# Attention sums with the channels on the partitions, in a fused attention and two-expert-layer kernel

### Which function is being tuned?

```python
def _attn_ref(r, k, v, w, u):
    B, H, S, D = r.shape
    state = np.zeros((B, H, D, D), dtype=np.float32)
    y = np.zeros_like(r)
    for t in range(S):
        kt, vt, rt, wt = (k[:, :, t], v[:, :, t], r[:, :, t], w[:, :, t])
        cur = np.einsum('bhd,bhe->bhde', u[None] * kt, vt)
        y[:, :, t] = np.einsum('bhd,bhde->bhe', rt, state + cur)
        state = wt[:, :, :, None] * state + np.einsum('bhd,bhe->bhde', kt, vt)
    return y
...
x = attn_out.transpose(0, 2, 1, 3).reshape(B * S, H * D)
x = _moe_ref(x=x, **moe_kwargs)          # logits = x @ w_gate + modality_bias[modality_id]; top 1 of 8 experts
return _moe2_ref(x=x, **moe2_kwargs)     # logits = x @ w_gate; top 1 of 8 experts, with a capacity
```

### What does the change do?

The masked sums are turned round: v (padded to 64 channels a head) is the stationary operand and A the moving one, so that the sums come out with channels on the partitions, 128 positions as columns; so do the state products, with the states stationary and Q moving. The bonus becomes a diagonal that ScalarE writes into A, and the mask a predicated copy of the scores over it. ScalarE takes the sums from PSUM, and one more product per chunk, with an identity beside the gate's weights, turns them into 96 output columns and 8 logits; ScalarE takes these too. The appended columns of v, its transposed copy and their loads go. Loads of decays, r and k cover all 128 rows. During the attention two experts are loaded in halves of a matrix instead of three in whole ones; experts 2 and 3 follow after the last group. Cut to its core:

```diff
             def load_w(g):
-                for rows in halves:
-                    sp.dma_start(wt[g % 2][rows, :], wseg[g, rows, :]).then_inc(w_loaded_in[g % 2], 16)
+                sp.dma_start(wt[g % 2][:, :], wseg[g]).then_inc(w_loaded_in[g % 2], 16)
 
             def load_rk(g):
-                for rows in halves:
-                    sp.dma_start(rkt[g % 2][rows, :, :], rk_in[g, rows, :, :]).then_inc(rk_loaded[g % 2], 16)
+                sp.dma_start(rkt[g % 2][:, :, :], rk_in[g]).then_inc(rk_loaded[g % 2], 16)
 
             def load_v(g):
                 sp.dma_start(vt[g % 2][:, :, :, :], v_in[g]).then_inc(v_loaded[g % 2], 16)
 
-            def load_vT(g):
-                sp.dma_start(vT[g % 2][:, :], vT_in[g]).then_inc(vT_loaded[g % 2], 16)
-
             def store_x(i):
 
-                sp.wait_ge(yy_evac, 4 * i + 4)
+                sp.wait_ge(rows_evac, 4 * i + 4)
                 pairs = GB // 2
                 b, q = divmod(i, pairs)
                 sp.dma_start(x_dram[0].rearrange("(b c p) (a n) -> b a p c n", b=B, p=P, n=2 * HD)[b, q],
                              out_pair[i % 2][:].rearrange("p c a n -> p c (a n)")).then_inc(x_stored, 16)
 
...
+                    sp.wait_ge(sums_filled, 2 * g + 2)
                     load_v(g + 2)
...
-                if g % 2:
-                    store_x(g // 2)
-                if g < 2 * (NSLOT - 1):
-                    n, part = divmod(g, 2)
-                    w_s, w_v = ((w1s, w1_v), (w2s, w2_v))[part]
-                    sp.dma_start(w_s[:, n], w_v[0][n]).then_inc(w_first, 16)
+                if g % 2 == 0 and g:
+                    store_x(g // 2 - 1)
+
+                n, part = divmod(g, 4)
+                near = slice(KF // 2 * (part % 2), KF // 2 * (part % 2) + KF // 2)
+                cols = slice(FH * (part % 2), FH * (part % 2) + FH)
+                if part < 2:
+                    sp.dma_start(w1s[:, n, :, cols], w1_v[0][n][:, :, cols]).then_inc(w_first[n], 16)
+                else:
+                    sp.dma_start(w2s[:, n, near, :], w2_v[0][n][:, near, :]).then_inc(w_first[n], 16)
+            store_x(NG // 2 - 1)
+            for n in range(NG // 4, NSLOT - 1):
+                sp.dma_start(w1s[:, n], w1_v[0][n]).then_inc(w_first[n], 32)
+                sp.dma_start(w2s[:, n], w2_v[0][n]).then_inc(w_first[n], 32)
             load_expert(sp, NSLOT - 1)
+
             def relay(n):
 
                 if n < NSLOT - 1:
-                    sp.wait_ge(w_first, 32 * (NSLOT - 1))
+                    sp.wait_ge(w_first[n], 64)
...
+            pool.wait_ge(ident_set, 1)
+            nc.gpsimd.tensor_copy(rows_gate[:, :, 0:HD].rearrange("p q (h e) -> p q h e", h=2),
+                                  ident[:].rearrange("p (h e) -> p h e", h=2)[:, :, 0:D].unsqueeze(1)
+                                  .to_broadcast([P, GB, 2, D])).then_inc(picks_set, 1)
...
-            def small_columns(g):
-
-                act.wait_ge(small_filled, g + 1)
+            def bonus(g, f):
+
+                if f == 0:
+                    act.wait_ge(bonus_filled, g + 1)
+                    nc.scalar.activation(C[:].rearrange("t c h -> t (c h)"),
+                                         bank[5][:, CC:CC + UW * CH].rearrange("t (c n) -> t c n", c=CH)[:, :, 0:2],
+                                         ACT.Copy).then_inc(c_evac, 1)
+                    if g == 0:
+                        act.wait_ge(ident_set, 1)
+                    act.wait_ge(c_evac, g + 1)
                 if g:
-                    if g > 1:
-                        act.wait_ge(cv_ready, g - 1)
-                    nc.scalar.activation(C[:].rearrange("t c h -> t (c h)"), small_ps[:, CC:CC + 2 * CH], ACT.Copy
-                                         ).then_inc(c_evac, 1)
-                if g < NG:
-                    act.wait_ge(v_loaded[g % 2], 16 * (g // 2) + 16)
-                    nc.scalar.activation(vt[g % 2][:, :, :, D:DV],
-                                         small_ps[:, VW:VW + 2 * E * CH].rearrange("t (c h e) -> t c h e", c=CH, h=2),
-                                         ACT.Copy).then_inc(vw_evac, 1)
-
-            def bonus(g):
-
-                act.wait_ge(c_evac, g + 1)
+
+                    act.wait_ge(sums_filled, 2 * (g - 1) + f + 1)
+                for c in range(CF):
+                    for hh in range(2):
+                        ins = nc.scalar.activation(A[:, f, hh, c, :], ident[:], ACT.Copy,
+                                                   scale=C[:, CF * f + c, hh:hh + 1])
+                ins.then_inc(diag_set, 1)
+
+            def sums_out(g, f):
+
+                act.wait_ge(sums_filled, 2 * g + f + 1)
                 if g:
-                    act.wait_ge(yy_evac, 2 * g)
-                for c in range(CH):
-                    for hh in range(2):
-                        ins = nc.scalar.activation(Cv[:, c, hh, :], vt[g % 2][:, c, hh, :], ACT.Copy,
-                                                   scale=C[:, c, hh:hh + 1])
-                ins.then_inc(cv_ready, 1)
+                    act.wait_ge(rows_filled, 2 * (g - 1) + f + 1)
+                nc.scalar.activation(sums[f][:], yy_ps[f][:, 0:CF * P], ACT.Copy).then_inc(sums_evac, 1)
+
+            def rows_out(g, f):
+
+                b, q = divmod(g, GB)
+                i = g // 2
+                if f == 0 and i >= 2:
+                    act.wait_ge(x_stored, 16 * (i - 1))
+                act.wait_ge(rows_filled, 2 * g + f + 1)
+                chunks = slice(CF * f, CF * f + CF)
+                rows = yy_ps[f][:, 0:CF * DG].rearrange("t (c n) -> t c n", c=CF)
+                nc.scalar.activation(out_pair[i % 2][:, chunks, g % 2, :], rows[:, :, 0:HD], ACT.Copy)
+                nc.scalar.activation(lg_part[:, b, chunks, :, q], rows[:, :, HD:DG], ACT.Copy).then_inc(rows_evac, 1)
 
             def spread_decay(g):
 
@@ -497,17 +516,24 @@
                     act.wait_ge(state_ready, g)
                 else:
                     act.wait_ge(zeros_set, 1)
-                nc.scalar.activation(decay[:, :, 1:CH], step_decay[:].unsqueeze(1).to_broadcast([P, DV, CH - 1]), ACT.Copy
+                nc.scalar.activation(decay[:, :, 1:CH], step_decay[:].unsqueeze(1).to_broadcast([P, D, CH - 1]), ACT.Copy
                                      ).then_inc(decay_ready, 1)
 
-            small_columns(0)
             spread_decay(0)
             for g in range(NG):
+                bonus(g, 0)
                 key_rows(g)
-                small_columns(g + 1)
-                bonus(g)
+                bonus(g, 1)
+                if g:
+                    sums_out(g - 1, 1)
+                    rows_out(g - 1, 0)
+                    rows_out(g - 1, 1)
                 if g + 1 < NG:
                     spread_decay(g + 1)
+                sums_out(g, 0)
+            sums_out(NG - 1, 1)
+            rows_out(NG - 1, 0)
+            rows_out(NG - 1, 1)
...
-                pe.wait_ge(qk_ready, 3 * g + 1)
-
-                pe.wait_ge(vw_evac, g + 1)
+                pe.wait_ge(qk_ready, 3 * g + 2)
+
                 if g:
-                    pe.wait_ge(c_evac, g)
+                    pe.wait_ge(kt_evac, g)
                     pe.wait_ge(state_ready, g)
                 for c in range(CH - 1):
                     dst = kt_ps[:, c * P:(c + 1) * P] if c < 4 else nw_ps[:, KT4:KT4 + P]
@@ -623,7 +648,7 @@
 
             def scores(g):
 
-                pe.wait_ge(qk_ready, 3 * g + 2)
+                pe.wait_ge(qk_ready, 3 * g + 3)
                 for f in range(2):
                     if g:
                         pe.wait_ge(sc_masked, 2 * (g - 1) + f + 1)
@@ -637,63 +662,79 @@
             def increments(g):
 
                 pe.wait_ge(kt_evac, g + 1)
+                pe.wait_ge(v_loaded[g % 2], 16 * (g // 2) + 16)
                 for c in range(CH - 1):
                     for hh in range(2):
-                        cols = nw_ps[HALF * hh:HALF * hh + HALF, 0:DV * CH].rearrange("d (e c) -> d e c", c=CH)
+                        cols = nw_ps[HALF * hh:HALF * hh + HALF, 0:D * CH].rearrange("d (e c) -> d e c", c=CH)
                         ins = nc.tensor.matmul(cols[:, :, c + 1], KT[:, c, HALF * hh:HALF * hh + HALF],
-                                               vt[g % 2][:, c, hh, :], start=True, stop=True)
+                                               vt[g % 2][:, c, hh, 0:D], start=True, stop=True)
                 ins.then_inc(new_filled, 1)
 
-            def small_columns(g):
-
+            def bonus(g):
+
+                pe.wait_ge(qk_ready, 3 * g + 1)
                 if g:
-                    pe.wait_ge(kt_evac, g)
-                    pe.wait_ge(qk_ready, 3 * g)
-                    for c in range(CH):
-                        ins = nc.tensor.matmul(small_ps[:, CC + 2 * c:CC + 2 * c + 2], rk[(g - 1) % 2][:, c, :],
-                                               usel[:, (g - 1) % GB, :], start=True, stop=True)
-                if g < NG:
```

(152 more changed lines are left out.)

53 lines of the change are left out of this document (26 added, 27 removed).

### What did one profiled run look like?

How to read it: one execution, slowest core, us unless ns; L and a number is a source line. 1 busy time by engine, 2 the same in 40 slices (tenths; PEclk the granted TensorE clock), 3 DMA queues, 4 the chain that set the end, 5 groups by cost and what they waited for, 6 DMA issues and landing times.

```text
span 498.0 us, 8967 instructions
## 1 busy us (share of the span) xinstructions
PE 458.4 (92%) x2739; PEld 397.3 (80%) x2739; DVE 379.2 (76%) x548; ACT 310.8 (62%) x516; POOL 125.1 (25%) x151
## 2 busy tenths in 40 slices
PE   6999999996969999999999992779999999999992
PEld 3899999996548888888888881469888988898882
DVE  7778887865758878888787852588989898989880
ACT  1332213332248888888888840169899989998970
POOL 4000000000032532222223210034444544454440
PEclk8767766775779999999999996979999999999997
DMA  8586988832644110577511003576686786210000
GB/s 296 99 233 209 273 247 247 226 115 64 237 159 143 33 51 25 163 261 252 174 48 32 28 16 86 190 248 217 257 260 211 264 274 224 85 29 33 26 16 4
DMA packets 38498, 75.40 MB, mean 151 GB/s; under 512 B 7076, under 2 KB 26622, under 8 KB 38480
## 3 DMA queue, kind: packets, MB, share of 16 engines
q1 hardware_dynamic: 32832, 65.58, 41.9%
q0 software_dynamic: 4096, 9.55, 5.7%
q10 hardware_dynamic: 1552, 0.05, 0.2%
HBM read 70.02 MB, written 8.31 MB: 157 GB/s over the span
## 4 chain that ended last, share of the span: by engine, by line
PE 76%; DMA 9%; DVE 7%; issue 3%; SPq 1%; ACT 1%; DVEq 0%; ACTq 0%; POOL 0%; POOLq 0%
PE bank L789 18%; PE bank L755 17%; PE bank L794 8%; PE bank L766 8%; PE bank L773 6%; PE bank L671 5%; PE bank L676 3%; DMA xrow<-x_rows,gidx 2%; PE bank L728 2%; DMA wt<-in_w_dram 2%; PE bank L742 2%; DMA w1s<-in_moe_w_dram 2%; PE bank L633 1%; PE bank L658 1%; DMA w2s<-in_moe_w_dram 1%
## 5 line engine op out<-in xcount | busy, mean ns | idle before, releaser
L1108 DVE TENSOR_TENSOR w_parts<-w1s,w_parts 128x1536 fp32r<-128x1536 f32 x60 | 105.4, 1760 | 46.8 <-ACT w_parts L537 46.8
L1116 DVE TENSOR_TENSOR w_parts<-w2s,w_parts 128x768 fp32r<-128x768 f32 x120 | 107.8, 957 | 0.0
L537 ACT ACTIVATE w_parts<-w1s 128x1536 fp32r x60 | 88.7, 1482 | 21.6 <-SPq L327 12.7
L755 PE MATMUL bank<-w_parts,xT_hi 128*128 128x512 f32 x360 | 99.5, 407 | 2.1 <-ACT xT_hi L551 2.1
L789 PE MATMUL bank<-w_parts,hT_hi 128*128 128x384 f32 x480 | 96.1, 341 | 0.6
L544 ACT ACTIVATE w_parts<-w2s 128x768 fp32r x120 | 94.6, 838 | 2.6
L789 PEld LDWEIGHTS bank<-w_parts,hT_hi 128*128 128x128 f32 x480 | 82.4, 188 | 7.3 <-issue 7.3
L755 PEld LDWEIGHTS bank<-w_parts,xT_hi 128*128 128x128 f32 x360 | 68.6, 195 | 15.3 <-issue 1.8
L402 POOL COPY gidx<-tok 128x1 int32 (+1 forms) x34 | 20.0, 590 | 205.5 <-DVE tok L1098 147.2
L766 PE MATMUL bank<-w_parts,xT_lo 128*128 128x512 f32 x180 | 53.5, 406 | 0.0
L794 PE MATMUL bank<-w_parts,hT_lo 128*128 128x384 f32 x240 | 51.2, 334 | 0.0
(11 more groups left out here) (135 smaller groups left out, 538.6 us busy)
## 6 DMA issues: line engine op xcount, KB each, us to landing
w1s<-in_moe_w_dram SPq DMA_DIRECT2D x16, 1536.0 KB, 6.7
w2s<-in_moe_w_dram SPq DMA_DIRECT2D x16, 1536.0 KB, 7.3
rkt<-in_rk_dram SPq DMA_DIRECT2D x12, 288.0 KB
vt<-in_v_dram SPq DMA_DIRECT2D x8, 336.0 KB, 3.7
vT<-in_vT_dram SPq DMA_DIRECT2D x8, 288.0 KB, 10.0
x_rows<-out_pair SPq DMA_DIRECT2D x4, 576.0 KB, 4.4
wt<-in_w_dram SPq DMA_DIRECT2D x12, 146.4 KB
rkt<-in_rk_dram SPq DMA_DIRECT2D x2, 768.0 KB
```

The costliest lines, as they stand in the source:

```text
L537: nc.scalar.activation(w1c[:, HI, :, cols], w1s[:, bass.ds(s, 1), :, cols].rearrange("p a k n -> p (a k) n"), ACT.Copy).then_inc(w1_hi[m], 1)
L755: nc.tensor.matmul(h_ps[f][:], xT[HI][:, q, :], w1c[:, z, q, cols], start=(q == 0 and z == HI), stop=False)
L1108: nc.vector.tensor_tensor(w1c[:, LO, :, cols], w1s[:, bass.ds(s, 1), :, cols].rearrange("p a k n -> p (a k) n"), w1c[:, HI, :, cols].bitca ...
L1116: nc.vector.tensor_tensor(w2c[:, LO, ks, :].rearrange("p k n -> p (k n)"), w2s[:, bass.ds(s, 1), ks, :].rearrange("p a k n -> p (a k n)"), ...
```

### How long did it take before?

| what | before |
| --- | --- |
| median of 3 runs | 505.73 us |
| the profiled execution: its own time / its span | 500.48 us / 498.0 us |
| PE, DVE, ACT busy over the span | 92%, 76%, 62% |
| last row addition of the attention ends in the chain | 120.72 us |
| 37 to 88 us: row additions L929, L931 on DVE | 3.7 us x8, 1.9 us x8 |
| 37 to 88 us: masks L901 on DVE, mean of one | 538 ns x16 |
| 37 to 88 us: state scans L913 on DVE, mean of one | 841 ns x6 |
| longest DMA piece of the chain in the attention | 10.73 us, wt |

### Faster or slower?

Run time went down by 5.3%.

The changed kernel takes 478.95 us, the median of 4 runs (475.08 to 480.46), against 506.06 us before; the ratio is 0.947, with a 95% interval of 0.940 to 0.954. The forecast was 491.5 us, so the gain is about twice the forecast one. Some executions fall in a slower state: the ratios leave them out, the medians do not, and the profiles of the last two kernels in the table of experiments are of such executions. The profiled execution after took 479.27 us with a span of 477.5 us, 20.5 us less than the 498.0 us of before; the profiled execution before was quicker than every timed run of its kernel, so about 6 of the 27 us lie in executions that no trace shows.

What follows compares the result with a forecast made beforehand. TensorE was taken to bound the attention: per group 9.1 us out, 6.6 in, 2.5 net, less 0.7 new waiting leaves 1.8, eight times 14 us; start and end about cancel. Forecast 491.5 us, range 482 to 501.

Steps and rivals of the forecast that it cites:

- The turned products: Attention, per group: masked sums from 4.7 to 1.8 us, state products from 2.7 to 1.5 us, priced by the scores.
- The products that turn the sums into rows: Attention, per group: 12 new full-array records with 104 moving columns, about 0.27 us each, adding 3.2 us.
- the forecast's 11.7: Attention group length: one group every 13.5 us before, with 1.8 us less per group left after new waiting.
- The turned sums: Attention, per group: masked sums with v stationary take 1.8 us instead of 4.7, the 20 state records 1.5 us.
- the 14 us of the whole forecast: Attention stage: 1.8 us saved per group, eight times, gives 14 us.
- New waiting: Attention, per group: one chain through three engines and banks shared by sums and rows add 0.7 us of waiting.
- the forecast's slow case: Attention: copies cost double, ScalarE's chain paces groups at 14 us, experts delay first gather; 512 us; chance of slower 0.05.
- Start and end: Attention's end about 1.5 us longer by the last evacuations, its start about as much shorter.
- The loads: Attention: fewer expert bytes relieve the load standing in the chain there; no size given.

Runs made afterwards that it cites:

- the last two kernels in the table of experiments: The kernel before with the new load order and shape alone, ratio 0.990; and with those loads plus repeated columns of the small products, ratio 0.963.

### Why the forecast had the direction right and the size wrong

**The main cause.** The attention was bound by TensorE, and the change both shortens its products and lets it run them at the high clock, until the waits for ScalarE's diagonals bound the group instead. A group went from 13.4 us at a mean clock of 0.70 to a steady 10.44 us at 1.0, with 9.24 us of busy TensorE in it. At the low clock the same changed group has 16.3 us of TensorE. The old group's products, 13.2 us of busy TensorE as they ran, come to at most 10.6 us at the high clock. So an estimate from these traces is: of the 3.0 us that a steady group lost, the clock is worth about 2.6 us and the shorter work 1.4 us (10.6 less 9.2), and 1.0 us came back as new waiting.

The clock's part was also tested apart from the work's. With the old products kept and the small ones only widened, 2 to 20 and 16 to 64 moving columns, the old kernel took 0.970 of its time (0.964 to 0.977), at mean clocks of 0.895 to 0.927 where the old kernel had 0.861 to 0.890. TensorE had more columns to move and no product less, so the shorter time is the clock's. These 3.0% are somewhat over half of the 5.3% of the whole change.

**The step that failed: one price for each product, whatever the clock.** The forecast took all its durations from a stage with a mean clock of 0.70, as if that were a property of the stage. It was a mean of two levels that alternated within each group: 1.00 from 69.8 to 72.4 us, 0.50 from 72.8 to 82.8 us, with TensorE busy through both. So the prices were mixed. The turned products were priced by the old scores, 1.8 us for 24 records, and 80 of 96 of those ran at the high level. What they replace, masked sums at 4.7 us and state products at 2.7, had run mostly at the low one. The products that turn the sums into rows were priced by the old state products, at the low level, 3.2 us; they measured 2.82 us at the low clock and 1.53 us at the high one. In all TensorE was to lose 2.5 us a group; a steady group lost 4.0 (13.2 less 9.2), of which 1.4 is less work at equal clock. The range ended at 482 us because no case in it had a changed clock. When the changed kernel's profiled execution had a low clock in part of its groups (bonus back at 2 columns, mean 0.77), they took 11.75 us in the mean, close to the forecast's 11.7.

**The turned sums.** The forecast took the masked sums at 1.8 us and the states at 1.5 us a group. In the changed kernel they measured 1.9 and 1.7 from 37 to 88 us, where the clock was mostly high. That this term came out is owed to the clock that the forecast left out: at the low one the same products take 3.0 and 2.55 us. With these two turned in the old kernel and all else left, at a clock of 0.76, they took 2.5 us a group each; the spacing of the groups fell by 1.1 us, from 13.43 to 12.34, where the forecast had counted 4.1 us for them. The attention ended 14.6 us earlier there, which is like the 14 us of the whole forecast by chance, since only 7.6 of them lie between the groups. The Trainium skill, TensorEngine Tiling (Array Packing), Performance Considerations, names this swap of the stationary and the moving operand when the moving one has at most 64 columns, with column tiling; the trace agrees for the sums, which moved 56 columns before: at the high clock twelve records on half the columns, 128 moving, take 0.81 us, and twelve of the old form on the full array, 56 moving, took 1.28 to 1.37 us in the widened old kernel.

**New waiting.** The forecast put it at 0.7 us a group. At the high clock TensorE waits 1.2 us (10.44 less 9.24), and 0.2 us of that was there before, so it is 1.0. It comes by ScalarE, as was said: with the diagonals written for the first group only, the steady group fell from 10.44 to 8.9 us. The predicated copies, which the forecast's slow case had at double the price of the old masks, took 579 ns each against 538.

**Start and end.** Both were missed, and together they are a third of what the attention gained in the profiled executions: its end came 21.6 us earlier, 14.8 of it between the groups, 3.2 at the start and 3.7 behind the last key transposes. The 14.8 us look like the forecast's 14 us, eight times 1.8, but by luck: the first two distances between groups, 13.1 and 12.6 us, lay mostly at the low clock, and a steady group gained 3.0 us. At the start 1.5 us was forecast; the first key transposes came at 10.35 us instead of 13.51. In the five profiles of the changed kernel and its variants they came at 10.3 to 10.5 us, and in the five of the old kernel and its variants at 11.0 to 14.3 us, so the change gains something there, and how much varies with the execution. The end was forecast 1.5 us longer: from the last key transposes to the first reduction of the logits it was 14.9 us and is 11.2 us. The clock of the last group's products was 0.64 and is 1.00, and VectorE prepares the routing's bias while it waits for the last evacuations, 1.7 us that stood behind them before. Of the 21.6 us, 2.4 us went again ahead of the first expert: the first gather's piece in the chain took 7.08 us, before 4.27 us, with the loads of the third and fourth expert still running. That those loads lengthened it was not tested.

**The loads.** They were said to relieve the chain. With their new shape and order alone the old kernel took 0.990 of its time (0.980 to 0.999): at most a small part, and perhaps none.

**What stays open.** The profiled executions differ by 21 us and the medians by 27. Timed executions of the kernel before had mean clocks of 0.861 to 0.890 and its profiled one 0.892, so the clock is the likely place, but there is no trace of them. What exactly makes the clock fall was not found, nor which part of the change keeps it up: the turned sums, the wide bonus and the missing gate products were not all tested one by one. It fell where TensorE ran or had just run products of few moving columns, or had just waited, and rose in or behind products with 104 or 128 moving columns. But doubling the 104-column products or the scores kept it up, and narrowing the bonus alone showed no loss in time. The Trainium skill, TensorE: Matmul & The Clock Gate, What's actually happening, says that the gate follows how busy the engine has been; here TensorE was busy 2.60 of 2.60 us ahead of a fall, by its records, so a busy share of 100% in the profile was no surety for the high clock.

### What carries over to other kernels?

Before a forecast takes durations from a stage, look at the granted clock in windows of a microsecond or less, not of 25: a mean of 0.70 may be two levels, and every product then has two prices. Price what goes and what comes at the same level, and give the time at both. When TensorE seems fully busy at a mean clock well below 1, ask first what would keep the clock up; turning the narrow products so that the long side moves, alone, shortened them and raised the mean clock from 0.70 to 0.76 here. An engine that takes work over (here ScalarE, from VectorE) can bound the group as soon as the clock is back, and its busy time does not show it: ScalarE was busy 6.60 of 10.44 us, and its diagonals still cost 1.5 us a group. Follow the chain of waits at the period hoped for.

### What did the runs show of the hardware that was not expected?

Adding work did not make a kernel slower, and perhaps faster: with 24 more records a group on TensorE it took 472.86 us against 478.95 us, though the intervals of the two ratios overlap. A wait of 1.6 us for a load was followed by 27 us at the low clock (82 to 109.2 us) in the widened old kernel, while TensorE was busy without a gap: one group took 17.82 us there, and its products come to at most 10.6 us at the high clock. Records cost almost the same with 2 moving columns as with 20, 1.43 us and 1.53 us for twelve at the high clock with a full stationary operand, and so do 104 (1.53 us), so the repeated columns were nearly free.
